# Attention and two expert layers on one core: the means of the first batch's v blocks on TensorE instead of VectorE, keys at the head of both load queues, and another layout of the v blocks

## Chip, core and metric

One Trainium2 chip, one of its cores. The metric is the device time of one execution in microseconds (us). Engines are called as in the profile: PE (TensorE), DVE (VectorE), ACT (ScalarE), POOL (GpSimd), SP (SyncE, which here only issues DMAs).

## What is computed

Four batches of eight heads attend over 768 positions of 64 elements. Beside a window of 15 positions to either side, every query sees 24 block summaries: the maximum of the keys, and the mean of the values, over blocks of 32 positions. The result goes through two expert layers.

```
k_sum = k.reshape(B, H, nb, block, D).max(axis=3)
v_sum = v.reshape(B, H, nb, block, D).mean(axis=3)
scores_s = scale * einsum('bhsd,bhnd->bhsn', q, k_sum) + log(block)
...
a = exp(scores_all - max(scores_all)); a = a / (sum(a) + 1e-09)
attn = matmul(a, concatenate([v, v_sum], axis=2))
x = _moe_ref(x=attn as rows of 512, ...)   # skip score, best of 8 experts per token, gated
out = _moe2_ref(x=x, ...)                  # greedy assignment, 384 tokens to each expert
```

## The kernel before

Everything is float32. A batch has `NH` = 12 half tiles of 64 queries (index g, 48 in all); a half tile handles all eight heads, in four pairs. Two half tiles make a tile t of 128 rows. For each g the stages are:

- PE `score(g)` (line 904): four products, each two instructions, of block-diagonal queries `qbd` with 96 window keys and 24 block maxima (`W` = 120 columns). The maxima of a batch come from DVE's `block_max` (line 1391) and are put beside the window's edge by POOL (lines 667 and 687), which raises `windows_made`.
- DVE `mask_scores(g)` (line 1402) adds the mask and takes the row maximum. ACT `exps(g)` (line 1261) takes exponents and row sums. DVE `invert(g)` (lines 1410, 1412) inverts the sums, POOL `scale(g)` (line 681) multiplies.
- PE `turn_p(g)` (line 914) transposes the probabilities, DVE `put_pT(g)` (line 1418) copies them out of PSUM, PE `attend(g)` (line 926) multiplies them with `vwin[g % 6]`: 96 rows of v and, in partitions 96 to 119 (`WK:W`), the 24 block means of all heads. Outputs are copied by ACT (line 1271) and DVE (line 1427), gates (line 950) and row transposes (line 937) follow.

PE runs `score(0)`, `score(1)`, then for each g: `score(g + 2)`, `turn_p(g)`, `attend(g - 1)`, gates or rows. Every engine executes its own list in order, so a wait holds all that stands behind it on that engine. The other engines have lists of the same kind, written out by hand.

**The v means.** `v_blocks[b % 2]` holds the blocks of a batch: partition = (head of a half of the heads, block), 96 of them; free = group (the half), 32 positions of 64 elements. They are in the memory of the expert weights (`weights01`), which is free until later. For batch 0 two DMAs of 768 KB on ACT's queue bring them (`load_blocks`, line 1241), and DVE's `first_mean` adds them up in five halvings for each group and scales (lines 1524, 1527), once after keys 0 and 1 and once after keys 2 and 3. The means then have (head, block) in partitions and are needed with the block alone in partitions: four DMAs on SP and four on ACT (`means_at`, lines 536 and 1295) put them straight into `vwin[0]` and `vwin[1]`, and four more go out to `vsum_dram` (`keep_means`, line 514), from where `load_means` (line 509) fetches them for half tiles 2 to 5. For batches 1 to 3 ACT loads eight pieces of 192 KB (`load_piece`, line 1249), POOL folds them (`fold`, line 651, and `average`, line 660), spread between its `scale(g)` calls, and `keep_means` and `load_means` carry them on. For batch 1, POOL waits for the first half of the pieces after `scale(3)` and for the second half after `scale(5)`.

**Order of the first loads.** SP: keys 0 and 1 of batch 0 (400 KB each, line 493), queries of tile 0 (two DMAs of 128 KB, line 498), keys 2 and 3, v windows 0 and 1 (192 KB each, line 504), queries 1, windows 2 and 3, queries 2; then it waits for the means; means of half tile 0, `keep_means(0)`, windows 4 and 5, queries 3, means from DRAM, gate weights, the four keys of batch 1, and then its loop over the tiles. ACT: the two block loads; then it waits for the means and issues those of half tile 1; `exps(0)`, `exps(1)`, and in its loop two pieces of batch 1 ahead of each of `exps(2)` to `exps(5)`.

DVE's list before the loop: memsets of the zero halves of all four query buffers (lines 1515, 1516), `block_max` 0 and 1, `first_mean(0)`, `block_max` 2 and 3, `first_mean(1)`, masks 0 and 1, `invert(0)`.

After attention come the token lists and the two expert layers (lines 983 to 1203), which the diff does not touch. ACT and SP load their weights.

Of the kernel before, what the change touches and what calls it, by code (L numbers as in the profile page):

```python
# [15 lines left out]
P = 128  # L16
# [24 lines left out]
class Semaphores:  # L41


    def __init__(self, sem):
        self.k_in = [sem(f"k_in{i}") for i in range(8)]
        self.first_chain = sem("first_chain")
# [114 lines left out]
def build(nc, q_turned, k_turned, v_rows, v, gates_packed, moe_w1, moe_w2, moe2_w1, moe2_w2, out):  # L161
    B, H, S, D = v.shape
# [39 lines left out]
    with ExitStack() as ctx:  # L202
# [11 lines left out]
        vsum_dram = dram("vsum_dram", (B, NB, H * D))  # L214
# [54 lines left out]
        v_mean = [mix[:, VR * DM + i * 2 * D:VR * DM + (i + 1) * 2 * D].rearrange("p (g d) -> p g d", g=2)  # L269
                  for i in range(2)]  # L270
# [191 lines left out]
        def v_ready(g):  # L462

            m = g // VR
            return 16 * (m + 1) + 16 * (m // 2 + 1) + (48 if g % VR < 2 else 0)

        def means_at(g, a_):

            return (vwin[g % VR][WK:W, :].rearrange("n (g a d) -> n g a d", g=2, d=D)[:, :, a_, :],
                    v_mean[0][a_ * NB:(a_ + 1) * NB])  # L470

        def vsum_rows(b, a_):

            return vsum_dram[b].rearrange("n (g a d) -> a n g d", g=2, d=D)[a_]
# [5 lines left out]
        def blocks_count(b, group):  # L480

            half = PIECES // 2 * 16
            return (16, half, 16 + half, 2 * half)[b]
# [5 lines left out]
        def _(sp):  # L489
# [58 lines left out]
            for t in range(NT):  # L548
                b, w = t // TB, t % TB
                if w == 4 and b + 1 < B:  # L550
                    keep_means(b + 1)
                if t >= 2:
                    store_tile(t - 2)
                if t + QR < NT:
                    sp.wait_ge(s.scored, 2 * t + 2)
                    load_queries(t + QR)
                if b >= 1 and b + 1 < B and w < 2:
                    sp.wait_ge(s.scored, NH * b)
                    load_k(b + 1, 2 * w)
                    load_k(b + 1, 2 * w + 1)  # L560
                if b + 1 < B and w == 4:
                    sp.wait_ge(s.v_sum_out, 64 * (b + 2))
# [51 lines left out]
        def _(pool):  # L614
# [42 lines left out]
            def average(b, groups):  # L657
                if b >= 2:
                    pool.wait_ge(s.v_sum_out, 64 * (b - 1))
                nc.gpsimd.tensor_scalar(v_mean[b % 2][0:HB, groups, :], v_blocks[b % 2][0:HB, groups, 0:D], 1.0 / BLOCK, None,  # L660
                                        ALU.mult).then_inc(s.v_mean_made, 1)
# [21 lines left out]
            FOLDS = 5  # L683
# [48 lines left out]
            for h in range(HT):  # L732
                b, n = h // NH, h % NH
                scale(h)
                if b + 1 < B:
                    nx = b + 1
                    g0, g1 = blocks_in[nx % 2], blocks_in[nx % 2 + 2]
                    if n == (3 if b == 0 else 1):
                        pool.wait_ge(g0, blocks_count(nx, 0))
                        fold(nx, 0, slice(0, 1))  # L740
                    elif n == (4 if b == 0 else 2):
                        fold(nx, 1, slice(0, 1))
                    elif n == (5 if b == 0 else 4):
                        pool.wait_ge(g1, blocks_count(nx, 1))
                        fold(nx, 0, slice(1, 2))
                    elif n == (6 if b == 0 else 5):
                        fold(nx, 1, slice(1, 2))
                    elif n == (7 if b == 0 else 6):
                        for step in range(2, FOLDS):
                            fold(nx, step, slice(0, 2))  # L750
                        average(nx, slice(0, 2))
# [11 lines left out]
            pool.wait_ge(s.v_sum_out, 64 * B)  # L763
# [113 lines left out]
        def _(pe):  # L877
# [78 lines left out]
            score(1)  # L956
            for g in range(HT + 2):
# [278 lines left out]
        def _(act):  # L1236
# [3 lines left out]
            def load_blocks(group):  # L1240
                act.dma_start(v_blocks[0][0:HB, group, :],
                              v[0].rearrange("h (n t) d -> (h n) (t d)", t=BLOCK)[group * HB:(group + 1) * HB, :]
                              ).then_inc(blocks_in[2 * group], 16)

            def load_piece(b, i):

                group, lo = 2 * i // PIECES, i % (PIECES // 2) * (2 * BLOCK * D // PIECES)
                hi = lo + 2 * BLOCK * D // PIECES
                act.dma_start(v_blocks[b % 2][0:HB, group, lo:hi],
                              v[b].rearrange("h (n t) d -> (h n) (t d)", t=BLOCK)[group * HB:(group + 1) * HB, lo:hi]  # L1250
                              ).then_inc(blocks_in[b % 2 + 2 * group], 16)
# [38 lines left out]
            for group in range(2):  # L1290
                load_blocks(group)
            act.wait_ge(s.v_mean_made, 2)
            for a_ in range(HB // NB):
                to, of = means_at(1, a_)
                act.dma_start(to, of).then_inc(v_in[1], 16)
            exps(0)
            exps(1)
            for g in range(HT + 2):
# [10 lines left out]
                if 0 <= after and after // NH + 2 < B and after % NH < PIECES:  # L1309
                    if after % NH == 0:  # L1310
                        act.wait_ge(s.v_mean_made, after // NH + 2)
                    load_piece(after // NH + 2, after % NH)
                if QUARTERS_AT <= g < QUARTERS_AT + 2 * C and g % 2 == QUARTERS_AT % 2:
                    if g == QUARTERS_AT:
                        act.wait_ge(s.v_mean_made, B + 1)
# [65 lines left out]
        def _(dve):  # L1381
# [132 lines left out]
            for i in range(QR):  # L1514
                v_.memset(qbd[i][0:QH, :, 1, :, :], 0.0)
                v_.memset(qbd[i][QH:P, :, 0, :, :], 0.0).then_inc(s.q_zeroed, 1)
            x0 = v_blocks[0]

            def first_mean(group):

                dve.wait_ge((s.blocks_in0, s.blocks_in2)[group], 16)
                for step in range(5):
                    half = BLOCK * D >> step + 1
                    v_.tensor_tensor(out=x0[0:HB, group, 0:half], in0=x0[0:HB, group, 0:half],
                                     in1=x0[0:HB, group, half:2 * half], op=ALU.add).then_inc(s.first_chain, 1)
                    dve.wait_ge(s.first_chain, 5 * group + step + 1)
                v_.tensor_scalar(v_mean[0][0:HB, group, :], x0[0:HB, group, 0:D], 1.0 / BLOCK, None, ALU.mult
                                 ).then_inc(s.v_mean_made, 1)

            block_max(0, 0)  # L1530
            block_max(0, 1)
            first_mean(0)
            block_max(0, 2)
            block_max(0, 3)
            first_mean(1)
# [3 lines left out]
            invert(0)  # L1539
            for g in range(HT + 2):  # L1540
# [323 lines left out]
_INS = ["q_turned", "k_turned", "v_rows", "v", "gates_packed", "moe_w1", "moe_w2", "moe2_w1", "moe2_w2"]  # L1864


def lay_out(q, k, v, moe_w_skip, moe_w_gate, moe2_w_gate, **rest):
# [10 lines left out]
    return dict(rest, v=v,  # L1878
# [22 lines left out]
```

## Time and profile before

| what | us |
|---|---|
| median of three runs (758.29 to 762.7) | 762.04 |
| the profiled execution | 764.25 |
| its span, first to last instruction | 762.3 |
| PE busy in it | 673.4 |
| attention's last transposes (line 937) begin | 177.08 |

The time of an execution holds some 2 us outside the span. The profile is of one execution; the durations below are from it. Queue q1 is SP's, q10 is ACT's, q0 is POOL's. A DMA issue has a duration on the queue of the engine that issues it (SPq, ACTq); the transfer lands later. In stretches, PEclk is the granted TensorE clock as a share of 2.4 GHz.

### The profile page before, as it was taken

To read this page: it belongs to the slowest core of one execution; us is meant where nothing else is said; L and a number is where in the kernel's file an instruction comes from. 1 tells how busy PE (TensorE), PEld (TensorE's weight loads), DVE (VectorE), ACT (ScalarE), POOL (GpSimd) and SP (SyncE) were. 2 spreads that over 40 slices of the span, in tenths; PEclk is the share of its full clock that TensorE was granted. 3 is DMA by queue.
4 is the path that set the end of the run, shared out by engine and by line. 5 is a ranking of instruction groups with operands and counts; after the bars stand their busy time and mean duration, and the time that the engine had idled before them with its cause. 6 is when DMAs were issued, how large, how long until landed. Compare 5 with 4: busy or idle time off the path is not lost.

```text
span 762.3 us, 15442 instructions
## 1 busy us (share of the span) xinstructions
PE 673.4 (88%) x5250; PEld 469.1 (62%) x5250; DVE 364.1 (48%) x1529; ACT 183.5 (24%) x638; POOL 204.3 (27%) x279
## 2 busy tenths in 40 slices
PE   0679898897799999942799999999999999999995
PEld 0568787786699998831564554645555555454552
DVE  6568888687332222257656374473654636300000
ACT  0457676671121112200010211102111111111210
POOL 5276768631333332320102102021020210320001
PEclk9889999999999999965599999999999999999998
DMA  9697988586690659310607034070340702570000
GB/s 231 142 261 211 283 237 252 156 291 211 235 368 25 244 190 408 136 10 24 221 22 279 28 136 156 14 278 28 112 181 14 276 31 87 206 278 15 28 14 28
DMA packets 63451, 120.89 MB, mean 159 GB/s; under 512 B 9940, under 2 KB 22236, under 8 KB 63208
## 3 DMA queue, kind: packets, MB, share of 16 engines
q1 hardware_dynamic: 51368, 89.16, 35.2%
q10 hardware_dynamic: 6480, 14.73, 6.3%
q0 software_dynamic: 5552, 16.31, 6.1%
q8 instruction: 33, 0.54, 0.3%
q14 instruction: 18, 0.15, 0.1%
HBM read 105.95 MB, written 15.80 MB: 160 GB/s over the span
## 4 chain that ended last, share of the span: by engine, by line
PE 73%; DVE 8%; DMA 8%; POOL 5%; issue 4%; ACT 1%; ACTq 1%; POOLq 0%; DVEq 0%; SPq 0%
PE bank L1188 23%; PE bank L1203 22%; PE bank L1047 5%; PE bank L1032 5%; PE bank L904 3%; PE bank L1117 3%; PE bank L926 2%; POOL weights L651 2%; PE bank L914 2%; POOL scratch L681 2%; DMA rows<-mix,idx_out 2%; DMA mix<-rows,idx_in 2%; DMA scratch<-in_k_turned 1%; PE bank L1150 1%; PE bank L937 1%
## 5 line engine op out<-in xcount | busy, mean ns | idle before, releaser
L1188 PE MATMUL bank<-scratch,weights 128*128 128x384 f32 x512 | 177.0, 500 | 0.2 <-issue 0.2
L1203 PE MATMUL bank<-weights,scratch 128*128 128x512 f32 x384 | 175.2, 601 | 0.0
L1188 PEld LDWEIGHTS bank<-scratch,weights 128*128 128x128 f32 x512 | 94.9, 193 | 62.5 <-issue 9.9
L1203 PEld LDWEIGHTS bank<-weights,scratch 128*128 128x128 f32 x384 | 69.8, 190 | 70.5 <-issue 68.3
L1261 ACT ACTIVATE scratch<-shared,neg_max 128x120 f32<-128x120 f32 x192 | 73.4, 383 | 45.7 <-DVE neg_max L1402 23.9
L904 PE MATMUL bank<-scratch 128*128 128x120 f32 x384 | 58.9, 301 | 21.7 <-POOL scratch L687 19.9
L1364 ACT ACTIVATE scratch<-bank 128x384 f32<-128x384 f32 x64 | 31.4, 490 | 152.9 <-PE bank L1188 152.9
L904 PEld LDWEIGHTS bank<-scratch 128*128 128x128 f32 x384 | 52.8, 211 | 22.9 <-issue 20.1
L855 POOL DMA_INDIRECT out<-scratch,idx x24 | 24.3, 1014 | 149.0 <-ACT scratch L1370 147.2
L681 POOL TENSOR_TENSOR scratch<-scratch,row_inv 128x480 f32<-128x480 f32 x48 | 47.3, 986 | 56.3 <-DVE row_inv L1412 55.4
L1402 DVE CUSTOM_DVE_ANT_0 shared<-bank,scratch 128x120 f32<-128x120 f32 x192 | 42.7, 279 | 25.4 <-PE bank L904 23.8
L1370 ACT COPY scratch<-bank 128x512 f32<-128x512 f32 x24 | 14.1, 586 | 151.8 <-PE bank L1203 151.8
L1032 PE MATMUL bank<-weights,mix 128*64 128x256 f32 x416 | 48.2, 380 | 1.9 <-DVE mix L1643 1.9
L840 POOL COPY idx<-token_list 128x3 int32 (+1 forms) x7 | 1.3, 186 | 177.7 <-DVE token_list L1743 171.6
L1047 PE MATMUL bank<-weights,mix 128*64 128x256 f32 x416 | 48.8, 382 | 0.0
L914 PE MATMUL bank<-ident,scratch 128*120 128x128 f32 x192 | 32.1, 293 | 18.0 <-POOL scratch L681 18.0
L1032 PEld LDWEIGHTS bank<-weights,mix 128*64 128x64 f32 x416 | 43.9, 137 | 3.1 <-issue 2.2
L1770 DVE TENSOR_TENSOR mix<-iota_keys,mix 128x1524 bf16<-128x1524 bf16 (+1 forms) x56 | 45.2, 849 | 1.0
L1117 PEld LDWEIGHTS bank<-mix 128*128 128x128 bf16 x840 | 26.7, 100 | 30.2 <-DVE mix L1764 10.8
L1047 PEld LDWEIGHTS bank<-weights,mix 128*64 128x64 f32 x416 | 42.9, 137 | 0.0
L1117 PE MATMUL bank<-mix 128*128 128x8 bf16 x840 | 28.4, 168 | 15.1 <-DVE mix L1770 8.9
L1785 DVE TENSOR_TENSOR mix<-bank,mix 127x8 bf16<-127x8 f32 (+2 forms) x35 | 5.7, 162 | 70.9 <-PE bank L1117 70.0
(250 smaller groups left out, 877.4 us busy)
## 6 DMA issues: line engine op xcount, KB each, us to landing
weights<-in_moe_w SPq DMA_DIRECT2D x20, 2048.0 KB, 7.7
scratch<-in_moe_w SPq DMA_DIRECT2D x8, 2048.0 KB, 17.5
mix<-in_v_rows SPq DMA_DIRECT2D x48, 192.0 KB
weights<-in_moe_w ACTq DMA_DIRECT2D x16, 512.0 KB, 5.3
scratch<-in_k_turned SPq DMA_DIRECT2D x16, 400.0 KB, 7.8
scratch<-in_q_turned SPq DMA_DIRECT2D x48, 128.0 KB, 5.5
weights<-in_v ACTq DMA_DIRECT2D x24, 192.0 KB, 4.9
rows<-row SPq DMA_DIRECT2D x12, 272.0 KB, 3.9
```

The lines of the kernel that those rows point to most:

```text
L681: nc.gpsimd.tensor_tensor(out=x, in0=x, in1=inv, op=ALU.mult).then_inc(s.p_scaled, 1)
L904: last = mm(sc[g % 2][:, h * W:(h + 1) * W].rearrange("p (r w) -> p r w", r=2), qbd[g // 2 % QR][:, h, :, :, g % 2].rearrange("p x n -> p ...
L914: last = nc.tensor.transpose(pt[g % 2][0:W, h * P:(h + 1) * P], probs[g % PR][:, h, :], ident[:, :])
L1032: last = mm(hb[q][j * TS:(j + 1) * TS, 0:FF // 4], xT1[:, c % 2, c // 2, :], w1[:, c, f:f + FF // 4], start=(c == 0), stop=(c == C - 1), s ...
L1047: last = mm(yb[n * TS:(n + 1) * TS, 0:HM], hT1[:, q, r, j, :], w2[:, f, n * HM:(n + 1) * HM], start=(q == r == j == 0), stop=(q == r == j ...
L1117: last = mm(counts[:, 0:E], reach[:, j // 2, :, j % 2], cand_h[:, j, :], start=(j == 0), stop=(j == NT - 1), skip_group_check=True)
L1188: last = mm(hb2[f % 2][:, 0:CAP], w1_sb[odd][:, c, f * P:(f + 1) * P], xT2[odd][:, c, :], start=(c == 0), stop=(c == C - 1), skip_group_ch ...
L1203: last = mm(yb2[c % 2][:, :], hT2[odd][:, f, c * P:(c + 1) * P], w2_sb[odd][:, f, :], start=(f == 0), stop=(f == FC - 1), skip_group_check ...
L1261: a.activation(probs[g % PR][:, h, :], masked[g % 2][:, h, :], ACT.Exp, bias=neg_max[:, g % 2, h:h + 1], scale=-1.0, accum_out=row_sum[:, ...
L1364: a.activation(hT2[odd][:, f, :], bank[3 + f % 2][:, 0:CAP], ACT.Relu).then_inc(s.hidden2_s, 1)
L1402: v_.tensor_tensor_reduce(masked[g % 2][:, h, :], bank[g % 2][:, h * W:(h + 1) * W], m, -SCALE, FAR, ALU.add, ALU.min, neg_max[:, g % 2, h ...
L1770: ins = v_.tensor_tensor(out=reach[:, a_:b_, 0:wide_r, :], in0=iota_keys[:, 0:wide_r, :].rearrange("p (o k) s -> p o k s", o=1).to_broadca ...
```

## The change

Batch 0: its v rows are loaded as they stand in memory, six tiles of 128 rows of 512 elements, into `rows_first` (the memory of `v_blocks`), in two DMAs of 768 KB on ACT's queue. PE multiplies each with a band matrix (`bands`: 1/32 where the row belongs to the block) and adds the six products up in partitions 96 to 119 of bank 6, which is where the means stand in `vwin`. This stands on PE between `score(1)` and the loop. DVE copies bank 6 to `vwin[0]`, ACT copies that to `vwin[1]`, and four DMAs on SP copy it to `vwin[2]` to `vwin[5]`.

Loads: keys 0 and 1 stay first on SP's queue, keys 2 and 3 go first on ACT's, ahead of the rows. SP holds windows 2 to 5 and queries 2 and 3 back until the rows are in, and the copies of the means, the gate weights and the keys of batch 1 until the means are made. DVE clears two of the four query buffers only after the block maxima.

Later batches: the blocks come from an array laid out by the host as (pair of heads, block) x (position, head of the pair, element), so a mean is 128 elements of a pair; POOL makes four folds of both halves, adds the halves and scales; one DMA of 96 rows stores the means, and `load_means` fetches them as four runs of 128 elements for each block.

```diff
@@ build @@
+        rows_first = weights01[:, 0:TB * DM].rearrange("p (j n) -> p j n", j=TB)
...
+        bands = part(2 * NB - 4)
@@ SP @@
             def load_means(g):
-                sp.dma_start(vwin[g % VR][WK:W, :], vsum_dram[b]).then_inc(v_in[g % VR], 16)
+                sp.dma_start(vwin[g % VR][WK:W, :].rearrange("n (a d) -> n a d", d=2 * D),
+                             vsum_dram[b].rearrange("(a n) d -> n a d", n=NB)).then_inc(v_in[g % VR], 16)
             def keep_means(b):
-                sp.wait_ge(s.v_mean_made, b + 2)
-                for a_ in range(HB // NB):
-                    sp.dma_start(vsum_rows(b, a_), v_mean[b % 2][a_ * NB:(a_ + 1) * NB]).then_inc(s.v_sum_out, 16)
+                sp.wait_ge(s.v_mean_made, b)
+                sp.dma_start(vsum_dram[b], v_mean[b % 2][0:HB, :]).then_inc(s.v_sum_out, 16)
...
             load_k(0, 0)
             load_k(0, 1)
             load_queries(0)
-            load_k(0, 2)
-            load_k(0, 3)
             load_window(0)
+            load_queries(1)
             load_window(1)
-            load_queries(1)
-            load_window(2)
-            load_window(3)
-            load_queries(2)
-            sp.wait_ge(s.v_mean_made, 2)
-            for a_ in range(HB // NB):
-                to, of = means_at(0, a_)
-                sp.dma_start(to, of).then_inc(v_in[0], 16)
-            keep_means(0)
-            for g in range(4, VR):
+            sp.wait_ge(s.rows_early, 16)
+            sp.wait_ge(s.rows_late, 16)
+            for g in range(2, VR):
                 load_window(g)
-            load_queries(3)
-            sp.wait_ge(s.v_sum_out, 64)
+                if g % 2:
+                    load_queries(g // 2 + 1)
+            sp.wait_ge(s.means_first, 1)
             for g in range(2, VR):
-                load_means(g)
+                sp.dma_start(vwin[g][WK:W, :], vwin[0][WK:W, :]).then_inc(v_in[g], 16)
@@ POOL @@
+            def average(b):
+                x = v_blocks[b % 2]
+                nc.gpsimd.tensor_tensor(out=x[0:HB, 0, 0:2 * D], in0=x[0:HB, 0, 0:2 * D], in1=x[0:HB, 1, 0:2 * D], op=ALU.add
+                                        ).then_inc(s.v_chain, 1)
...
-            FOLDS = 5
+            FOLDS = 4
@@ PE @@
             def attend(g):
...
+                if g < 2:
+                    pe.wait_ge((s.means_first, s.means_second)[g], 1)
...
             score(0)
             score(1)
+            pe.wait_ge(s.bands_made, 4)
+            for j in range(TB):
+                if j % 3 == 0:
+                    pe.wait_ge((s.rows_early, s.rows_late)[j // 3], 16)
+                last = mm(qx[WK:W, :], bands[:, NB - 4 - 4 * j:2 * NB - 4 - 4 * j], rows_first[:, j, :],
+                          start=(j == 0), stop=(j == TB - 1))
+            last.then_inc(s.first_sums, 1)
@@ ACT @@
-            for group in range(2):
-                load_blocks(group)
-            act.wait_ge(s.v_mean_made, 2)
-            for a_ in range(HB // NB):
-                to, of = means_at(1, a_)
-                act.dma_start(to, of).then_inc(v_in[1], 16)
+            for h in (2, 3):
+                act.dma_start(keys[0][:, h, :], k_turned[0, :, h, :]).then_inc(s.k_in[h], 16)
+            for j in (0, 3):
+                act.dma_start(rows_first[:, j:j + 3, :],
+                              v_rows[0, WINDOW + j * P:WINDOW + (j + 3) * P, :].rearrange("(j p) n -> p j n", p=P)
+                              ).then_inc((s.rows_early, s.rows_late)[j // 3], 16)
             exps(0)
             exps(1)
+            act.wait_ge(s.means_first, 1)
+            a.copy(vwin[1][WK:W, :], vwin[0][WK:W, :]).then_inc(s.means_second, 1)
...
                     if after % NH == 0:
-                        act.wait_ge(s.v_mean_made, after // NH + 2)
+                        if after < NH:
+                            act.wait_ge(s.first_sums, 1)
+                        else:
+                            act.wait_ge(s.v_mean_made, after // NH)
@@ DVE @@
+            clear_queries(0)
+            clear_queries(1)
+            v_.memset(bands, 0.0).then_inc(s.bands_cleared, 1)
+            dve.wait_ge(s.bands_cleared, 1)
+            for i in range(4):
+                v_.memset(bands[i * BLOCK:(i + 1) * BLOCK, NB - 4 + i:NB - 3 + i], 1.0 / BLOCK).then_inc(s.bands_made, 1)
+            for h in range(HP):
+                block_max(0, h)
+            clear_queries(2)
+            clear_queries(3)
             dve.wait_ge(s.masks_made, 13)
             mask_scores(0)
             mask_scores(1)
             invert(0)
+            dve.wait_ge(s.first_sums, 1)
+            v_.tensor_copy(vwin[0][WK:W, :], bank[6][WK:W, :]).then_inc(s.means_first, 1)
```

## Rows read from the trace of the kernel before

**Rows 1.** The page: chain by engine; groups: busy us, mean ns | idle before.
```profile
PE 73%; DVE 8%; DMA 8%; POOL 5%; issue 4%; ACT 1%; ACTq 1%; POOLq 0%; DVEq 0%; SPq 0%
...
L1188 PE MATMUL bank<-scratch,weights 128*128 128x384 f32 x512 | 177.0, 500 | 0.2 <-issue 0.2
L1203 PE MATMUL bank<-weights,scratch 128*128 128x512 f32 x384 | 175.2, 601 | 0.0
...
L1032 PE MATMUL bank<-weights,mix 128*64 128x256 f32 x416 | 48.2, 380 | 1.9 <-DVE mix L1643 1.9
```
**Rows 2.** Chain of waits up to 38 us: start us, us, what.
```profile
1.27 10.91 DMA scratch<-in_k_turned
...
21.61 1.70 ACTq L1295
...
30.37 7.75 DMA weights<-in_v
```
**Rows 3.** Timelines of DVE, POOL and PE, 12 to 36 us: start, us, what.
```profile
12.20 0.95 DVE L1391 TENSOR_REDUCE scratch<-scratch 128x24 f32<-128x768 f32 x1 [4.99 <-DMA scratch<-in_k_turned]
...
23.66 0.28 DVE L1402 CUSTOM_DVE_ANT_0 shared<-bank,scratch 128x120 f32<-128x120 f32 x1 [0.68 <-PE bank L904]
...
17.51 0.43 POOL L687 COPY scratch<-scratch 128x288 f32<-128x288 f32 x1 [1.54 <-DVE scratch L1391]
...
18.37 1.42 POOL L687 COPY scratch<-scratch 128x288 f32<-128x288 f32 x1
...
19.88 4.70 PE L904 MATMUL bank<-scratch 128*128 128x120 f32 x24 [19.88 <-POOL scratch L687]
30.26 1.11 PE L914 MATMUL bank<-ident,scratch 128*120 128x128 f32 x4 [5.68 <-POOL scratch L681]
...
32.85 1.06 PE L914 MATMUL bank<-ident,scratch 128*120 128x128 f32 x4
...
35.50 0.60 PE L914 MATMUL bank<-ident,scratch 128*120 128x128 f32 x4
```
**Rows 4.** Stretches of the start: length, busy of each engine, PEclk, DMA share, GB/s.
```profile
2.00:20.90 18.90, 1.02 (x5) 1.05 (x6) 12.69 (x21) 0.00 (x0) 9.20 (x22) 1.00 1.04 252
20.90:28.40 7.50, 3.69 (x21) 3.50 (x20) 2.41 (x19) 2.58 (x8) 0.00 (x0) 0.91 0.09 19
28.40:46.90 18.50, 14.85 (x168) 12.92 (x168) 12.71 (x73) 12.65 (x63) 9.69 (x10) 0.85 1.01 257
```
**Rows 5.** DMA queues from 5.3 to 8 us: packets, MB, share of time.
```profile
q10 hardware_dynamic: 75, 0.49, 73.2%
q1 hardware_dynamic: 70, 0.22, 33.9%
```
**Rows 6.** Groups by line and shape, up to 60 us: busy us, mean ns.
```profile
L1418 DVE COPY shared<-bank 120x512 f32<-120x512 f32 x9 | 6.1, 679 | 1.8 <-PE bank L914 1.8
...
L1515 DVE MEMSET scratch<- 64x512 f32 x4 | 1.9, 485 | 0.6 <-issue 0.5
...
L660 POOL TENSOR_SCALAR mix<-weights 96x128 f32<-96x128 f32 x1 | 0.6, 553 | 0.1
```
**Rows 7.** Timelines of POOL and PE, 46 to 57 us.
```profile
46.86 2.48 POOL L651 TENSOR_TENSOR weights<-weights 96x512 f32<-96x512 f32 x2 [2.81 <-DMA weights<-in_v]
...
56.36 0.98 POOL L681 TENSOR_TENSOR scratch<-scratch,row_inv 128x480 f32<-128x480 f32 x1 [0.47 <-DVE row_inv L1412]
...
48.07 1.20 PE L904 MATMUL bank<-scratch 128*128 128x120 f32 x8 [1.80 <-DMA scratch<-in_q_turned]
...
54.84 1.06 PE L914 MATMUL bank<-ident,scratch 128*120 128x128 f32 x4
```
**Rows 8.** Waits on SP's queue: waited us, times, longest.
```profile
SPq L504 <- PE bank L926: 38.1, 22, 5.5
```
**Rows 9.** A stretch before the first transposes: length, PE and PEld busy of line 904, PEclk, DMA.
```profile
28.20:30.20 2.00, 0.00 (x0) 0.00 (x0) 0.50 0.52 110
```

More of the change, by code:

```diff
@@ L45, in __init__ @@
         self.k_in = [sem(f"k_in{i}") for i in range(8)]
-        self.first_chain = sem("first_chain")
+        self.bands_cleared = sem("bands_cleared")
+        self.bands_made = sem("bands_made")
+        self.rows_early = sem("rows_early")
+        self.rows_late = sem("rows_late")
+        self.first_sums = sem("first_sums")
+        self.means_first = sem("means_first")
+        self.means_second = sem("means_second")
         self.kmax = sem("kmax")
@@ L158, in __init__, with build @@
         self.scattered2 = sem("scattered2")
-def build(nc, q_turned, k_turned, v_rows, v, gates_packed, moe_w1, moe_w2, moe2_w1, moe2_w2, out):
-    B, H, S, D = v.shape
+def build(nc, q_turned, k_turned, v_rows, v_blocked, gates_packed, moe_w1, moe_w2, moe2_w1, moe2_w2, out):
+    B = k_turned.shape[0]
+    H, D = 2 * k_turned.shape[2], k_turned.shape[1] // 2
+    S = v_rows.shape[1] - 2 * WINDOW
     HP = H // 2
@@ L268, in build @@
         vwin = [mix[:, i * DM:(i + 1) * DM] for i in range(VR)]
-        v_mean = [mix[:, VR * DM + i * 2 * D:VR * DM + (i + 1) * 2 * D].rearrange("p (g d) -> p g d", g=2)
-                  for i in range(2)]
+        v_mean = [mix[:, VR * DM + i * 2 * D:VR * DM + (i + 1) * 2 * D] for i in range(2)]
+        bands = part(2 * NB - 4)
         pT = [shared[:, 512 * i:512 * (i + 1)] for i in range(2)]
@@ L464, in v_ready @@
             m = g // VR
[L465 to L474, printed above, removed]
+            return 16 * (m + 1) + 16 * (m // 2) + (16 if g % VR >= 2 else 0)
         def kmax_count(b):
@@ L482, in blocks_count @@
             half = PIECES // 2 * 16
-            return (16, half, 16 + half, 2 * half)[b]
+            return (0, half, half, 2 * half)[b]
         block = ctx.enter_context(nc.Block())
@@ L655, in fold @@
                 pool.wait_ge(s.v_chain, v_links[0])
[L657 to L660, printed above, removed]
+            def average(b):
+                x = v_blocks[b % 2]
+                nc.gpsimd.tensor_tensor(out=x[0:HB, 0, 0:2 * D], in0=x[0:HB, 0, 0:2 * D], in1=x[0:HB, 1, 0:2 * D], op=ALU.add
+                                        ).then_inc(s.v_chain, 1)
+                v_links[0] += 1
+                pool.wait_ge(s.v_chain, v_links[0])
+                if b >= 3:
+                    pool.wait_ge(s.v_sum_out, 16 * (b - 2))
+                nc.gpsimd.tensor_scalar(v_mean[b % 2][0:HB, :], x[0:HB, 0, 0:2 * D], 1.0 / BLOCK, None,
                                         ALU.mult).then_inc(s.v_mean_made, 1)
@@ L750, in _ @@
                             fold(nx, step, slice(0, 2))
-                        average(nx, slice(0, 2))
+                        average(nx)
                     elif n == 8:
@@ L762, in _ @@
             pool.wait_ge(s.attended, HT)
-            pool.wait_ge(s.v_sum_out, 64 * B)
+            pool.wait_ge(s.v_sum_out, 16 * (B - 1))
             nc.gpsimd.memset(xg, 0.0).then_inc(s.place_cleared, 1)
@@ L1238, in _ @@
             credit(act, s.hidden_made, s.xpT_made, s.hidden2_s, s.y2_s, s.x2T_made)
[L1240 to L1243, printed above, removed]
             def load_piece(b, i):
[L1247 to L1250, printed above, removed]
+                wide = nv // PIECES
+                group, lo, hi = 2 * i // PIECES, i * wide, (i + 1) * wide
+                act.dma_start(v_blocks[b % 2].rearrange("p g x -> p (g x)")[0:HB, lo:hi], v_blocked[b, :, lo:hi]
                               ).then_inc(blocks_in[b % 2 + 2 * group], 16)
@@ L1314, in _ @@
                     if g == QUARTERS_AT:
-                        act.wait_ge(s.v_mean_made, B + 1)
+                        act.wait_ge(s.v_mean_made, B - 1)
                     load_quarter((g - QUARTERS_AT) // 2)
@@ L1513, in _, with clear_queries @@
             v_.memset(half_at[TS:P, :], -1.0)
-            for i in range(QR):
+            def clear_queries(i):
                 v_.memset(qbd[i][0:QH, :, 1, :, :], 0.0)
                 v_.memset(qbd[i][QH:P, :, 0, :, :], 0.0).then_inc(s.q_zeroed, 1)
[L1517 to L1535, printed above, removed]
+            clear_queries(0)
[8 more added lines that the diff above has]
+            clear_queries(3)
             dve.wait_ge(s.masks_made, 13)
@@ L1877, in lay_out @@
     wide = gates.shape[1]
-    return dict(rest, v=v,
+    v_blocked = v.reshape(batch, heads // 2, 2, seq // BLOCK, BLOCK, dim).transpose(0, 1, 3, 4, 2, 5)
+    return dict(rest, v_blocked=v_blocked.reshape(batch, heads // 2 * seq // BLOCK, -1),
                 q_turned=q_turned.reshape(batch * seq // (2 * half), 2 * dim, heads * half),
```

6 lines of the change are left out of this document (3 added, 3 removed).

## Prediction, made before the changed kernel ran

> **What bounds the kernel now.** I read the page first: the chain that ended last lies on PE for 73%, and the largest groups are the expert matmuls of lines 1188 and 1203 [rows 1]. The change touches none of these, only the start of attention, so the question is what holds the first 60 us. The chain of waits, read next, shows it: up to 38 us PE hardly appears [rows 2]. The chain runs through the load of keys 0 and 1, the block maxima of DVE with the first v sums (line 1524) between them, the sums again, four small DMAs that ScalarE's queue issues (line 1295), the table load and exponents of ScalarE, and then the load of the v blocks of batch 1, on which POOL's fold (line 651) waits. The timeline of the engines gives the times [rows 3]: POOL's last copy of block maxima from 18.37, first scores at 19.88, first transposes of probabilities (`turn_p(0)`) at 30.26, the next at 32.85 and 35.50, after which a tile takes some 2.6 us. The stretches show the transfers [rows 4]: 252 GB/s from 2 to 20.9 us (4.76 MB), almost nothing until 28.4 us while everybody waits for the means, then 257 GB/s again until 46.9 us (4.75 MB). So the start has two limits: a chain of dependences until 30 us, and the transfers, which set 38 to 48 us.
>
> **The change, step by step.** Times of the new kernel are estimates from the rows named.
>
> *Keys.* Before, the 8 KB packets of the v blocks (queue q10, ScalarE's) went turn by turn with the 3.2 KB packets of the keys (q1, SP's): 75 against 70 packets from 5.3 to 8 us, but 0.49 against 0.22 MB [rows 5]. So key 1 landed at 12.2 [rows 2]. Now both queues begin with two keys of 0.41 MB: 1.64 MB at 252 GB/s are 6.5 us, from 2.0 to 8.5, say 8.8. DVE's memsets are cut to four ahead of the maxima (0.49 each [rows 6]); the bands add five smaller memsets, by that row 2.5 us at most and nothing at least; they end before key 1 is there, and I take nothing. The maxima take 0.95 each [rows 3]: at 8.8 us two or three are left, so the last ends at about 11.7. POOL follows with two copies for a head, the second 0.43 us where nothing disturbs it [rows 3]: windows ready at about 12.4 instead of 19.8. The 1.42 us of the last copy before fell together with line 1524, which is gone.
>
> *Queries 0.* They stand third on SP's queue, 512 packets of 512 bytes, 32 to each of 16 DMA engines. If packets still take turns, one row packet of 2 KB passes for each: 32 x 2.5 KB = 80 KB an engine, at 15.8 GB/s (252 / 16) 5.1 us, so the queries land at 8.8 + 5.1 = 13.9. If the queues shared bytes evenly it would be 8.8 + 0.52 MB / 252 = 10.9, and the windows (12.4) would bind. By the rows I take turns: first scores at 14.0, 5.9 us sooner. The two pairs of memsets moved behind the maxima end at 11.7 + 2.5 = 14.2 and are covered by these scores.
>
> The Trainium skill says that spreading transfers over issuing engines gives no bandwidth, for all run on the same 16 DMA engines (DMA: Bandwidth & Descriptors, "Issuing engines are not separate DMA queues"). The 252 GB/s agree. By it alone the keys would gain nothing; the gain above is of order, not of bandwidth, since 1.5 MB less stand in front of the last key.
>
> *Rows and sums.* By the time the first sums can end, 1.64 MB of keys, 1.57 MB of rows, 0.52 of queries 0 and 1 and 0.39 of two windows have to come: 4.13 MB / 252 = 16.4, so all of it by 18.4 at the latest, the first three rows by about 13. Scores 0 and 1 keep PE from 14.0 to 17.7 (before, PE began them at 19.88 and DVE got the second at 23.66 [rows 3]: 3.8 us). Then six products of 128x512, each two instructions. Line 1203 has the same shape: 175.2 us for 384, 0.456 each at the full clock [rows 1]; twelve are 5.5 us, 17.7 to 23.2. The fewer columns of the output (24) buy nothing in that price. At the half clock four transposes take 1.06 instead of 0.60 [rows 3, 7], 1.8 times, so the sums then take 10.0. I take the full clock: before, after the same two scores, the third took only 24.58 - 23.6 = 1.0 us against 1.9 for each of the two [rows 3].
>
> *Means and the first tile.* DVE's copy costs at most the 0.68 of 120x512 (line 1418 [rows 6]), and I take no more for ScalarE's. Behind DVE's wait stand the masks of tile 2 and everything of DVE; POOL's scale 1 waits for the inverse behind them. Behind ScalarE's wait stand the v pieces of batch 1 and exponents 2. Behind PE's wait stands score 2. All of this is released at 23.2 to 24. Tile 0's masks, exponents and scale end at about 20.5 and are covered by the sums. So score 2 to 24.2 (1.0), `turn_p(0)` at 24.2 against 30.26: -6.1. Masks of tile 2 to 25.2, inverse and scale 1 (1.0, as line 681 in [rows 7]) to 26.6, `turn_p(1)` 26.7 against 32.85; `turn_p(2)` about 28.8 against 35.50: -6.7, because PE was at half clock there before and now is warm. What is late next is the exponents of tile 2.
>
> *Four copies of the means on SP* replace eight DMAs that went through DRAM. They wait for 24 us, and tile 2 is attended at about 31, so they are hidden. Windows 2 to 5 and queries 2 and 3 are held back until the rows are in (18.4); their 1.31 MB land by about 24, also in time.
>
> *The fold of batch 1.* POOL waited 2.81 us for the second half of the blocks (46.86) and PE 1.8 us for queries 4 (48.07), with the half clock after it [rows 7]. Both were set by the transfers. All bytes up to there are 4.76 + 0.14 + 4.75 = 9.65 MB [rows 4]; the change moves the same, and the idle stretch of 7.5 us goes. At 252 to 257 GB/s without a gap they take 38 us, so at best 40; what stands behind the last piece on the other queue, by the code a window and one query DMA or so, 0.35 MB, need not be in by then: about 38.5. POOL would be ready at 44.06 - 6.7 = 37.4. So it still waits about 1.1 us and its chain is 46.86 - 38.5 = 8.4 us ahead. The folds themselves keep their elements: four steps, an add of 128 and a scale of 128 stand for five steps, the last of 128, and a scale of 128 (0.55 us [rows 6]). I take nothing there, and at most one such instruction more or less, 0.55, for each of three batches.
>
> *Later batches* store means with one DMA instead of four. SP waits 38.1 us for attended tiles in this stage [rows 8], so its time is covered: nothing. The pieces and their sizes are the same.
>
> *After attention* everything is released by attention's end, the weight loads too; line 1032 waits for no weights and line 1188 for 0.2 us [rows 1]. The head start is kept.
>
> Sum: -6.7 at the loop, -1.7 more at the fold, -8.4. The profiled execution took 764.25 (span 762.3 and 1.95 around it), 0.3% over the median of 762.04; so 755.9 for it and 753.6 against the median.
>
> **Rivals.**
> *Cold sums.* PE may wait for rows after score 1, or not have its clock back. Before, PE had nothing from 24.6 to 30.2 and the granted clock from 28.2 on was 0.50, the level of 1.2 GHz [rows 9]. For it: rows stand last in their queue. Against: 18.4 at the latest. Price 10.0 - 5.5 = 4.5 at the first tile; the fold's wait of 2.81 then vanishes whole instead of by 1.7: -8.4 + 4.5 - 1.1 = -5.0, 757. The Trainium skill says the same of a PE that waits (TensorE: Matmul & The Clock Gate, "HAM oscillation"): idle gaps drop it from 2.4 to 1.2 GHz. The clock of that stretch agrees.
>
> *The start is given back at the transfers.* The pieces of batch 1 take turns with 1.64 MB of keys of batch 1, as before. If these are issued sooner against them than I think, or a gap of 3 to 4 us comes back while SP waits for the means at 24 us, the fold comes at 42 instead of 38.5: -4.9, also 757. For it: SP holds the keys behind its wait for the means. Against: pieces are issued at once after it.
>
> *Slower.* The sums stand in PE's order ahead of score 2, so every tile waits for the last row. It decides at 30.26 - 1.0 = 29.3: if sums end later, the kernel loses. With rows at 21, as late as the last transfer before (20.9), PE idle since 17.7 and so at half clock: 21 + 10.0 = 31, score 2 at half clock 2.0, `turn_p(0)` at 33, +2.7 at the first tile and so at the end: 764.7. Against: it needs the rows 2.6 us later than all bytes together take.
>
> *No q0 delay* (bytes shared evenly): first scores at 12.5, sums from 16.2 with a short wait until 18.4 for the last three, done at 21.5; another -1.5, and a shorter wait at POOL's fold cannot follow, as the transfers bind: -9 to -10, 752. It is one end of the forecast's own range.
>
> **How the numbers follow.** About 1% (7.6 us) is what a measurement can tell from no change; -8.4 lies just beyond. Forecast with its shades (-6.5 to -11): 0.63, five sixths of it past 7.6 us; cold sums 0.15, given back 0.18, both within 1%; slower 0.04, of which half is over 1%. So faster 0.52, same 0.46, slower 0.02. Own range of the forecast: 751 to 755.5. The range for 8 in 10 takes in both middle rivals and the end without waits: 748 to 760.
>
> **What would show it.** Right: first scores near 14, last maximum near 11.7, sums twelve instructions of 5 to 6 us together, `turn_p(0)` near 24, fold (first of the second half) near 38.5 with a wait of about 1, attention's last transpose about 8 us sooner than 177. Wrong: scores at 12 or after 16 (the queue's turns), sums of 9 us or more (clock), a hole of PE between score 1 and the sums, POOL waiting 3 us or more for blocks, or a later stretch at half clock that was not there before.

## The result, and the profile after

The changed kernel takes 753.21 us (median of six), the one before 760.81 (median of its six): the ratio on record is 0.9875, with an interval of 0.9844 to 0.9906, so 7.2 to 11.9 us less. (It is not the quotient of these two medians, 0.990; that lies inside the interval.) The profiled execution took 750.57 (span 748.6).

The start of attention, on the timelines of DVE, POOL and PE of the changed kernel (start, us, what):

```profile
7.01 2.67 DVE L1397 TENSOR_REDUCE scratch<-scratch 128x24 f32<-128x768 f32 x3 [1.56 <-DMA scratch<-in_k_turned]
...
9.75 0.43 POOL L685 COPY scratch<-scratch 128x288 f32<-128x288 f32 x1
...
11.38 3.74 PE L902 MATMUL bank<-scratch 128*128 128x120 f32 x16 [11.38 <-DMA scratch<-in_q_turned]
...
15.05 5.99 PE L961 MATMUL bank<-weights,scratch 128*24 128x512 f32 x12
...
21.08 0.70 DVE L1540 COPY mix<-bank 24x512 f32<-24x512 f32 x1 [4.73 <-PE bank L961]
...
22.01 0.60 PE L912 MATMUL bank<-ident,scratch 128*120 128x128 f32 x4
...
24.53 0.65 PE L912 MATMUL bank<-ident,scratch 128*120 128x128 f32 x4 [0.98 <-POOL scratch L679]
...
26.76 0.60 PE L912 MATMUL bank<-ident,scratch 128*120 128x128 f32 x4
```

Against [rows 3]: the last block maximum is done at 9.7, the windows at 10.2 (18.37 + 1.42 = 19.8 before), first scores start at 11.38 (19.88), and it is the queries that release them. The six products stand between 15.05 and 21.04, and the transposes of half tiles 0, 1 and 2 come at 22.01, 24.53 and 26.76: 8.3, 8.3 and 8.7 us sooner.

The fold of batch 1, the scores of half tile 8 with the queries of tile 4, the transposes behind them, and the end of attention:

```profile
37.77 2.49 POOL L644 TENSOR_TENSOR weights<-weights 96x512 f32<-96x512 f32 x2 [2.42 <-DMA weights<-in_v_blocked]
...
38.77 1.20 PE L902 MATMUL bank<-scratch 128*128 128x120 f32 x8 [1.50 <-DMA scratch<-in_q_turned]
...
41.38 1.11 PE L912 MATMUL bank<-ident,scratch 128*120 128x128 f32 x4 [1.41 <-POOL scratch L679]
...
166.41 0.66 PE L937 MATMUL bank<-ident,shared 128*128 128x128 f32 x4
```

Both waits of [rows 7] are still there, 2.42 us instead of 2.81 and 1.50 instead of 1.80, with the half clock behind them (granted 0.50 from 41.3 to 47.1 us); only the whole stands 9.1 us earlier. From half tile 12 to half tile 31 the transposes lead those of the kernel before by 9.2 us, without any drift. The last transposes of attention begin at 166.41 instead of 177.08: 10.7 us. The other 1.5 us come between the transposes of half tiles 31 and 32, before and then after:

```profile
125.73 0.93 PE L914 MATMUL bank<-ident,scratch 128*120 128x128 f32 x4 [1.40 <-POOL scratch L681]
...
129.86 0.60 PE L914 MATMUL bank<-ident,scratch 128*120 128x128 f32 x4
```

```profile
116.56 0.65 PE L912 MATMUL bank<-ident,scratch 128*120 128x128 f32 x4 [1.42 <-POOL scratch L679]
...
119.19 0.60 PE L912 MATMUL bank<-ident,scratch 128*120 128x128 f32 x4
```

The granted clock was 0.57 from 126.6 to 129.8 in the first and 1.00 from 116.5 to 119.2 in the second. So 9.2 us are what the change gained in this pair, and the 1.5 belong to a spell of half clock that one of the two profiles has.

The spans differ by 13.7 us; the remaining 3 lie in the expert layers, which the change does not touch (from their first products to the end of the span 566.8 us before and 563.7 after, and 562.9 to 564.5 in the experiments below on the changed kernel and in the one with the keys alone), so the profiled execution of before was some 3 us long there. The first products of the expert layers, before and then after:

```profile
195.52 3.68 PE L1032 MATMUL bank<-weights,mix 128*64 128x256 f32 x32 [1.92 <-DVE mix L1643]
```

```profile
184.86 3.67 PE L1039 MATMUL bank<-weights,mix 128*64 128x256 f32 x32 [1.99 <-DVE mix L1644]
```

The transfers, in stretches of the changed kernel (columns as in [rows 4]):

```profile
2.00:15.50 13.50, 4.12 (x17) 3.64 (x18) 8.50 (x27) 2.88 (x10) 6.83 (x22) 1.00 0.96 304
...
20.90:23.00 2.10, 2.10 (x18) 2.03 (x18) 1.48 (x8) 0.86 (x2) 0.00 (x0) 1.00 0.14 28
...
28.40:37.80 9.40, 7.97 (x107) 6.68 (x105) 7.77 (x39) 6.30 (x31) 6.51 (x7) 1.00 1.04 286
```

The first stretch moves 304 GB/s, against 263 from 2 to 15.5 us in the kernel before, so the keys, the rows and the first queries are in by 15.5 us. Then the hole of 7.5 us of [rows 4] has become a short one, near 21 to 23 us, but it is still a hole.

### The profile page after: what moved, and what is told of

The parts are those of the page before. It is cut to its first block, busy times and chain, and to the rows that moved or that the text cites. A ratio compares the mean times of both kernels' runs of the same rounds, so it can differ in the third digit from the quotient of the medians.

```text
span 748.6 us, 15441 instructions
## 1 busy us (share of the span) xinstructions
PE 675.2 (90%) x5262; PEld 465.7 (62%) x5262; DVE 358.5 (48%) x1523; ACT 184.2 (25%) x639; POOL 201.8 (27%) x279
## 4 chain that ended last, share of the span: by engine, by line
PE 71%; DMA 8%; DVE 8%; POOL 5%; issue 5%; ACT 1%; POOLq 1%; SPq 0%; ACTq 0%; DVEq 0%
PE bank L1195 23%; PE bank L1210 22%; PE bank L1054 4%; PE bank L902 4%; PE bank L1039 4%; DMA rows<-mix,idx_out 3%; PE bank L1124 3%; PE bank L926 2%; DMA mix<-rows,idx_in 2%; POOL scratch L679 2%; PE bank L912 2%; PE bank L1157 1%; POOL weights L644 1%; DVE shared L1408 1%; DMA scratch<-in_q_turned 1%
## 5 line engine op out<-in xcount | busy, mean ns | idle before, releaser
L902 PEld LDWEIGHTS bank<-scratch 128*128 128x128 f32 x384 | 51.3, 205 | 14.7 <-issue 12.2
```

The source lines that it names most:

```text
L902: last = mm(sc[g % 2][:, h * W:(h + 1) * W].rearrange("p (r w) -> p r w", r=2), qbd[g // 2 % QR][:, h, :, :, g % 2].rearrange("p x n -> p ...
```

## Experiments

Each states the end of attention in its profile (start of the last transposes of line 937 of before) beside the ratio to the kernel before. These ends hold spells of half clock (granted clock near 0.5) that come, mostly at half tiles 31 or 37, in one profile and not in another, or last longer there; they are worth 1 to 1.5 us each. So the table also has the start of the transposes of half tiles 0, 16 and 30, in us.

| kernel | half tile 0 | half tile 16 | half tile 30 | end of attention |
|---|---|---|---|---|
| before | 30.26 | 80.33 | 121.52 | 177.08 |
| the change | 22.01 | 71.16 | 112.35 | 166.41 |
| keys in one queue | 25.90 | 75.39 | 116.58 | 172.18 |
| keys first alone | 28.14 | 78.08 | 121.56 | 174.26 |
| old layout | 22.07 | 71.44 | 113.57 | 166.28 |
| late keys of batch 1 | 21.69 | 67.61 | 108.92 | 164.27 |
| pieces ahead | 21.67 | 67.61 | 108.80 | 164.20 |
| warm PE, late keys | 19.53 | 65.72 | 106.92 | 161.14 |
| all three | 19.38 | 65.77 | 106.99 | 162.22 |

**Keys in one queue.** What are the keys' places worth when the sums are on PE? The edit moves keys 2 and 3 to SP's queue and behind queries 0, both at once.

```diff
@@ SP @@
             load_queries(0)
+            load_k(0, 2)
+            load_k(0, 3)
             load_window(0)
@@ ACT @@
-            for h in (2, 3):
-                act.dma_start(keys[0][:, h, :], k_turned[0, :, h, :]).then_inc(s.k_in[h], 16)
```

> The changed kernel with keys 2 and 3 back on SP's queue behind queries 0, and only the rows on ScalarE's. Theory (order of the loads, then transfers): keys 2 and 3 now take turns with the rows and land near 13 instead of 8, first scores near 15.5 instead of 11.38, first transposes near 26 instead of 22.0; the second half's fold waits less and comes at 39.5 to 40 instead of 37.8, so the end is 2 us later than with the change, 0.990 of before. Rival (the first tile is carried to the end unchanged): 4 us later, 0.993. If the queue of the keys does not matter: 0.9875 and scores near 11.4.

Measured 755.45 us, 0.9916 (0.9888 to 0.9944). PE and POOL of this kernel:

```profile
14.97 3.74 PE L904 MATMUL bank<-scratch 128*128 128x120 f32 x16 [14.97 <-POOL scratch L687]
...
25.90 0.60 PE L914 MATMUL bank<-ident,scratch 128*120 128x128 f32 x4
...
42.00 2.48 POOL L646 TENSOR_TENSOR weights<-weights 96x512 f32<-96x512 f32 x2 [2.75 <-DMA weights<-in_v_blocked]
```

Scores and transposes came where they were expected. The fold did not: it came at 42.0, not 39.5 to 40, and POOL waited 2.75 instead of less. The first tile was 3.9 us later and the fold 4.2. The bytes up to the fold are the same, so they did not set it. In the trace the rival was right: the delay is carried on whole, 4.2 us from the fold to half tile 37. Attention ended at 172.18; the other 1.5 us against the change come from half tile 37 to 39, where this profile stays longer at half clock (granted 0.51 from 140.4 to 147). In time the two kernels lie closer, 755.45 against 753.21 us, and their intervals overlap.

**Keys first alone**, on the kernel before: keys 2 and 3 off SP's list and first on ScalarE's, ahead of the v blocks.

```diff
@@ SP @@
-            load_k(0, 2)
-            load_k(0, 3)
@@ ACT @@
+            for h in (2, 3):
+                act.dma_start(keys[0][:, h, :], k_turned[0, :, h, :]).then_inc(s.k_in[h], 16)
             for group in range(2):
                 load_blocks(group)
```

> The kernel before with only the keys' order of the change (keys 2 and 3 first on ScalarE's queue, then the v blocks). Theory: the sums on DVE and the small DMAs behind them stay on the path; scores can start near 13, but DVE is through with the second sums near 19 instead of 21.6, first transposes near 27.7 instead of 30.26, the end 2.6 us sooner, 0.9965 of before. Rival (the order of keys is the whole gain): first transposes near 22 to 23, 0.988.

Measured 760.38 us, 0.9981 (0.9954 to 1.0007), not clear of no change. First transposes of this kernel, and the sums on DVE (line 1524) ahead of them:

```profile
11.27 2.97 DVE L1524 TENSOR_TENSOR weights<-weights 96x1024 f32<-96x1024 f32 x5 [3.19 <-DMA weights<-in_v]
...
16.10 3.13 DVE L1524 TENSOR_TENSOR weights<-weights 96x1024 f32<-96x1024 f32 x5
...
28.14 1.11 PE L912 MATMUL bank<-ident,scratch 128*120 128x128 f32 x4 [5.88 <-POOL scratch L679]
```

28.14 against an expected 27.7: the keys are early, but DVE now waits 3.19 us for the v blocks, and its second sums still stand ahead of the first mask. Up to half tile 16 the lead on the kernel before is 2.3 us; it is lost by half tile 21, after POOL waited 0.62 us at 78.59 for the pieces of batch 2 and PE ran at half clock (granted 0.58 from 82.2 to 86.3). Attention ended at 174.26, and the 2.8 us between the ends are two spells of half clock that only the profile of before has. At half tile 16 the sums on PE with one queue for the keys lead by 4.9, both parts together by 9.2: in the trace the two are worth more together, because each alone leaves the other's chain in place (here DVE's sums, there first scores at 14.97 behind the block maxima).

**The old layout of later batches**, on the changed kernel: head halves in partitions, five folds, four stores, whole rows fetched.

```diff
-            FOLDS = 4
+            FOLDS = 5
@@ keep_means @@
-                sp.dma_start(vsum_dram[b], v_mean[b % 2][0:HB, :]).then_inc(s.v_sum_out, 16)
+                for a_ in range(HB // NB):
+                    sp.dma_start(vsum_rows(b, a_), v_mean[b % 2][a_ * NB:(a_ + 1) * NB]).then_inc(s.v_sum_out, 16)
```

> The changed kernel with the later batches as before: blocks with one head's half in a partition, five folds, four stores of the means, means fetched as whole rows. Theory: nothing, 0.9875 within 0.003, POOL's fold lines take the same time. Rival (fewer store DMAs and shorter POOL work are worth something): 1 to 2 us slower than the change, 0.989 to 0.990, with later attention stages further behind than the first.

Measured 752.73 us, 0.9886 (0.9843 to 0.9929); the end of attention was 166.28 against 166.41. In between its transposes stood 1.2 us behind those of the change (half tile 30), after POOL had waited 0.40 us for the pieces of batch 2. That need not be the layout: the kernel before has the old layout too, and its distance to the change stays at 9.2 us from half tile 12 to 31. The new layout is worth nothing that can be seen.

**Keys of batch 1 later**, on the changed kernel.

```diff
@@ SP @@
-            for h in range(HP):
-                load_k(1, h)
             for t in range(NT):
...
                     load_queries(t + QR)
+                if t == 1:
+                    for h in range(HP):
+                        load_k(1, h)
```

> The changed kernel with the four keys of batch 1 issued in SP's loop at tile 1, behind queries 4 and 5 and windows 6 and 7. Theory (the fold at 37.8 and queries 4 are late because they take turns with these 1.64 MB): POOL's wait of 2.42 and PE's of 1.50 go, the fold starts near 35.4, the maxima of batch 1 are still in time near 44, the end 2.4 to 4 us sooner than with the change, 0.983 to 0.985. Rival (all bytes together bind, the wait moves to the keys): DVE waits for the keys of batch 1 and the time is that of the change, 0.9875.

Measured 747.5 us, 0.9804 (0.9754 to 0.9853). POOL's second half, and the scores of half tile 8 (queries of tile 4):

```profile
34.98 2.49 POOL L645 TENSOR_TENSOR weights<-weights 96x512 f32<-96x512 f32 x2
...
36.79 1.10 PE L903 MATMUL bank<-scratch 128*128 128x120 f32 x8
```

No wait stands at either line, and the half clock behind them is gone too (granted 1.00 from 36.8 to 47.1). From half tile 9 to 28 this kernel is 3.6 us ahead of the change, within the 2.4 to 4 that were expected. Attention ended at 164.27, only 2.1 us sooner: 1.3 were lost from half tile 37 to 39, where its spell of half clock lasts longer than that of the change (granted 0.50 from 132.7 to 138.4).

**Pieces of batch 1 ahead of the wait for the means**, on the changed kernel.

```diff
@@ ACT @@
+            for i in range(PIECES):
+                load_piece(1, i)
             exps(0)
             exps(1)
             act.wait_ge(s.means_first, 1)
...
-                if g < PIECES // 2:
-                    load_piece(1, 2 * g)
-                    load_piece(1, 2 * g + 1)
```

> The changed kernel with all eight v pieces of batch 1 issued right behind the rows on ScalarE's queue, ahead of the exponents and of the wait for the means. Theory (the second half's fold at 37.8 is late because the pieces are held behind that wait and then take turns with the keys of batch 1): the hole in the transfers from 20.9 to 23 us goes, the fold starts near 35.4 without a wait, queries 4 are in time, the end of attention is 2 to 3 us sooner than with the change (166.4), 0.980 to 0.984 of before. Rival (all bytes together bind): the fold stays at 37 or later, 0.9875.

Measured 747.18 us, 0.9796 (0.9752 to 0.9841). The stretch of the hole, and the fold:

```profile
20.90:28.40 7.50, 6.52 (x75) 5.86 (x75) 5.77 (x35) 5.53 (x25) 2.48 (x3) 1.00 0.99 233
```

```profile
34.96 2.50 POOL L644 TENSOR_TENSOR weights<-weights 96x512 f32<-96x512 f32 x2
```

The stretch moved 233 GB/s (185 with the change), the fold needed no wait, and attention ended at 164.20. Two different edits, one that takes the competitor away and one that starts earlier, remove the same wait with the same gain (both stand at 67.61 at half tile 16): the pieces were late because they start only after the means and then take turns with the keys of batch 1.

**A warm PE, with the late keys.** Fourteen products of the identity with itself, into a bank that is not yet used, from the first block maximum on.

```diff
@@ PE @@
             pe.wait_ge(s.identity, 1)
+            pe.wait_ge(s.kmax, 1)
+            for _ in range(14):
+                mm(bank[5][:, 0:P], ident[:, :], ident[:, :], start=True, stop=True, skip_group_check=True)
             score(0)
```

> The kernel with the late keys of batch 1 and, ahead of score 0, fourteen products of the identity with itself on PE (an unused bank), started when the first block maximum is made. If PE's half clock at its start costs what the rows say, scores 0 and 1 take 2.2 us instead of 3.74 and the sums 5.3 instead of 5.8, the first transposes come near 19.7 instead of 21.7, and since no transfer binds any more the 2 us are carried to the end of attention (162.2 instead of 164.3), 0.977 to 0.979 of before. If the rows or tile 0's masks and exponents bind instead, 21 or later and nothing at the end.

Measured 745.84 us, 0.9789 (0.9736 to 0.9841). PE's start:

```profile
5.43 4.88 PE L958 MATMUL bank<-ident 128*128 128x128 f32 x28 [5.43 <-DVE scratch L1401]
11.19 2.12 PE L903 MATMUL bank<-scratch 128*128 128x120 f32 x16 [0.88 <-DMA scratch<-in_q_turned]
13.23 5.33 PE L965 MATMUL bank<-weights,scratch 128*24 128x512 f32 x12
...
19.53 0.60 PE L913 MATMUL bank<-ident,scratch 128*120 128x128 f32 x4
```

The sixteen score instructions took 2.12 us instead of 3.74 and the sums 5.33 instead of 5.76. The first transposes were 2.2 us sooner than with the late keys alone, half tile 16 1.9 us, and attention ended at 161.14, 3.1 us sooner; 1.1 of it come from half tile 37 to 39, where its spell of half clock is shorter than the one just named. So what the first scores and the sums take is on the path, and 1.6 of the 2.0 us were in the scores.

**All three edits.**

> The changed kernel with the late keys of batch 1, the pieces of batch 1 ahead of the wait, and the fourteen products ahead of score 0. Theory: the 0.55 us that POOL still waits for blocks with late keys and the warm start goes, nothing else is left of transfers; the end of attention near 160.6 (161.1 with the two, 166.4 with the change), 0.975 to 0.978 of before. Rival (pieces now take turns with the queries and windows that tiles 1 and 2 need): first tiles later by 1 us or more, 0.980.

Measured 746.37 us, 0.9773 (0.9739 to 0.9808), attention's end at 162.22. The expected end (160.6) was missed. The rival is not the reason: the scores of half tile 4 started after a gap of 0.40 us and the fourth transposes came at 27.09 instead of 26.80, but from half tile 8 to 31 the kernel stands within 0.1 us of the one without the pieces ahead. The fold needs no wait (0.55 us in the one without), and still nothing is gained after it; the 1.1 us at the end come with a spell of half clock at half tile 31. The four faster versions (0.9773 to 0.9804) cannot be told apart by their intervals; all are clear of the kernel before, and the intervals of three of them lie wholly below 0.9844, the lower end of the change's.

**Small packets, twice.** Both on the kernel before, to see how the two queues share. The first wrote each block load as four runs of 2 KB in a partition.

> The kernel before with its two block loads of batch 0 written as four runs of 2 KB in each partition instead of one of 8 KB; nothing else changed. If the queues take turns packet by packet, the keys now get 3.2 of 5.2 KB instead of 3.2 of 11.2: key 1 lands near 7 to 8 instead of 12.2, the blocks later, and the first 8 us move 300 GB/s or more if it was the 8 KB runs that held the rate at 250. If the queues share bytes evenly, key 1 lands near 9 to 12 and the rate stays.

It left the queues as they were. Queue rows from 5.3 to 8 us (packets, MB):

```profile
q10 hardware_dynamic: 75, 0.48, 70.3%
q1 hardware_dynamic: 76, 0.24, 34.1%
```

0.48 MB in 75 packets are still 6.4 KB each: runs that lie side by side in memory were moved as one, so nothing was tested. The second cut the loads into DMAs over columns:

```diff
@@ ACT @@
-                act.dma_start(v_blocks[0][0:HB, group, :],
-                              v[0].rearrange("h (n t) d -> (h n) (t d)", t=BLOCK)[group * HB:(group + 1) * HB, :]
-                              ).then_inc(blocks_in[2 * group], 16)
+                for lo in range(0, BLOCK * D, 512):
+                    act.dma_start(v_blocks[0][0:HB, group, lo:lo + 512],
+                                  v[0].rearrange("h (n t) d -> (h n) (t d)", t=BLOCK)[group * HB:(group + 1) * HB, lo:lo + 512]
+                                  ).then_inc(blocks_in[2 * group], 16)
```

> The kernel before with each of the two block loads of batch 0 cut into four DMAs over 512 columns, so that a run is 2 KB by itself (in the first attempt the runs lay side by side and were moved as one). If the queues take turns packet by packet, key 1 lands near 7 to 8 instead of 12.2 and the first 8 us move well over 258 GB/s if it was the 8 KB runs that held the rate; the sums on DVE then wait for the blocks, and the first transposes come 1 to 3 us sooner. If the queues share bytes, or the blocks' 96 partitions set the rate, key 1 stays near 12.

DVE's second maximum and the stretch from 2 to 8 us:

```profile
7.66 0.95 DVE L1392 TENSOR_REDUCE scratch<-scratch 128x24 f32<-128x768 f32 x1 [0.44 <-DMA scratch<-in_k_turned]
```

```profile
2.00:8.00 6.00, 0.00 (x0) 0.00 (x0) 4.60 (x9) 0.00 (x0) 4.58 (x18) 1.00 0.92 252
```

Key 1 was there at 7.7 instead of 12.2. From 5.3 to 8 us ScalarE's queue moved 228 packets with 0.40 MB and SP's 343 with 0.38, where it had been 75 with 0.49 against 70 with 0.22: with shorter runs the blocks got a smaller share of the bytes. That goes with turns by packets, though the counts are not one to one here, and the blocks were also asked for later, for ScalarE's eight issues ran until 5.8 us (two until 2.1 before). The rate settles nothing: 252 GB/s against 258 from 2 to 8 us, but 293 against 227 from 8 to 12 us, with another mix of loads. One execution each, 768.04 and 762.45 us beside medians of 762.99 and 763.51, says nothing of the time.

## Why the prediction was right, step by step

The forecast was 753.6 us, 8.4 less than before; 753.21 were measured, 7.6 less by the medians and 9.5 by the ratio. The first tile and its path went as described; the step at the fold did not, and that the total fits so closely is in part luck.

- *Keys.* Right in kind, and faster than forecast: windows at 10.2 instead of 12.4. The transfers moved 336 GB/s from 2 to 8 us, where the sum took the 252 of [rows 4].
- *Queries 0.* The turns were right. From 8 to 11.3 us the queues of the changed kernel stand at

```profile
q10 hardware_dynamic: 404, 0.79, 72.9%
q1 hardware_dynamic: 406, 0.32, 35.0%
```

  404 against 406 packets, 0.79 against 0.32 MB. The mis-sized term is the rate: at 339 GB/s, as this stretch has it, the 80 KB an engine take 3.8 us instead of 5.1, and they begin with the keys in at about 7 instead of 8.8. That makes 10.8 instead of 13.9; the scores started at 11.38. The prediction had named scores at 12 as a sign that the turns were wrong. The sign came, and the packets show that it was the rate.
- *Sums.* 5.99 us against 5.5. The longest of the twelve instructions took 1.05 us, the median 0.59, and the granted clock reads 1.00; the rival of cold sums (10.0) did not happen. They began at 15.05 without a wait for rows.
- *First tile.* 8.3 us sooner instead of 6.1, and 8.7 instead of 6.7 at half tile 2: scores 2.6 us ahead of the forecast, less the 0.5 of the sums.
- *The fold.* Here the prediction's mechanism failed: "the idle stretch of 7.5 us goes", and the bytes without a gap were to set 38.5, with a wait of 1.1. The fold came at 37.77, so the number was near, but POOL waited 2.42. The keys in one queue showed that the fold moves with the first tile (3.9 and 4.2 us), and the pieces ahead and the late keys that it depends on where pieces and keys are issued. What binds is the restart of the loads after the means. Two errors offset: the first tile gained 2 us more than forecast, and of its wait of 2.81 the fold lost 0.4 us, not 1.7. The number at the fold was near by luck.
- *Later batches and the rest.* Nothing for the layout, as forecast: the lead stays at 9.2 us to half tile 31. The 1.5 us after it are the spell of half clock shown above. Such spells come and go between the profiles, and no run here tells what decides on them.
- *Rivals.* None of the four came true as a whole. The cautions of "given back" pointed at the right place, the turns with the keys of batch 1; the wait was simply kept, not enlarged.

The Trainium skill's rule that more issuing engines give no bandwidth (DMA: Bandwidth & Descriptors, "Issuing engines are not separate DMA queues") fits the run with the keys in one queue: from 2 to 15.5 us it moved 323 GB/s, the change with keys in both 304. What the two queues changed was the order.

## What to carry to other kernels

Work out separately what sets the first tile and what restarts the loads behind it. A wait that is removed upstream is carried on in full when the loads behind it are issued after the same event, and then the cheapest next gain is to issue those loads ahead of the wait, or to move the competitor behind them; here both together gained nothing over one (half tile 16 at 65.77 against 65.72). When two queues feed one stage and both have packets to move, count packets, not bytes: in the rows above the queue with the larger runs got the larger share. And when two profiles are compared, follow the distance from tile to tile: a step in it where one of them alone is at half clock need not be the change's.

## What the runs showed that was not expected

- The rate at the start depends on what is loaded. From 2 to 8 us it was 258 GB/s in the kernel before, with blocks over 96 partitions in runs of 8 KB beside the keys, and 336 to 357 with keys and rows over 128 partitions (the change, and the kernel with pieces ahead). In the kernel with the keys first alone it was 349 while the keys came, and 249 from 8 to 12 us, when almost all bytes were blocks. Partitions and length of runs differ together; no run changed the partitions alone, and the one with 2 KB runs does not settle it.
- PE's first work was slow with a granted clock that read 1.00: sixteen score instructions took 3.74 us from 11.38 on, and 2.12 after 4.9 us of other products. In the first microseconds the durations show a slow PE and that column does not.
